# The splits of the hidden values and of the weights in joint pieces, in another order on three engines, with the second weights loaded into a stage

## What was changed

The hi, lo and raw tiles of the hidden blocks become slots of shared tiles, so that T3 with T1, T2 with T4, and B21 with B22 are split by one `high` and one `low` each (B11 stays alone). Weight blocks are split several at a time (`w1_highs`, `w1_lows`: 2, 3 and 2 blocks; `wd_high`, `wd_low`, `wd_sum`: both units of the pair in one instruction; `half_high`, `half_low`: all seven blocks). The raw second weights A11, S3 and A22 are loaded into a stage at place 5 of the round before, instead of over the old ones at places 0 and 1. In `moe_step` of the three engines the calls stand in another order. The cut diff (layouts, semaphore names and the ends of the loops left out):

```diff
+PARTS = 4
+PART_OF = {O_B11: 0, O_T3: 1, O_T1: 1, O_T2: 2, O_T4: 2, O_B21: 3, O_B22: 3}
+
+H_PLACES = [O_B11, O_B21, O_B22, O_T3, O_T1, O_T2, O_T4]
+
+
+WD_SPLITS = 6
+WD_COUNT = {O_A11: 1, O_S3: 2, O_A22: 3, O_S2: 4, O_S1: 5, O_S4: 5, O_A12: 6}
+WD_SUMS = {O_S3: 1, O_S1: 2, O_S2: 3, O_S4: 4}
...
+        def load_stage(hf):
+
             if hf:
-                sp.wait_ge(dn_done, NPROD * (TP * hf - 1) + DN_COUNT[o])
+                sp.wait_ge(wd_ready, WD_SPLITS * (hf - 1) + WD_COUNT[O_S2])
+            if hf > SPLIT_FIRST:
+                sp.wait_ge(half_kept, 32 * min(2 * (hf - SPLIT_FIRST), 2 * KC))
             for j in range(2):
-                src = stream[stream_row(2 * hf + j, 2 + row)]
-                sp.dma_start(wd_raw[j][:, o, :], src[:, col * WW:(col + 1) * WW]).then_inc(wd_loaded[o], 16)
+                sp.dma_start(stage[1 if hf else 0][:, j, 0:2, :],
+                             stream[stream_row(2 * hf + j, 2)].rearrange("p (h n) -> p h n", h=2))\
+                    .then_inc(wd_loaded, 16)
+                sp.dma_start(stage[1 if hf else 0][:, j, 2, :], stream[stream_row(2 * hf + j, 3)][:, WW:2 * WW])\
+                    .then_inc(wd_loaded, 16)
+
+        def load_a12(hf):
+            if hf:
+                sp.wait_ge(dn_done, NPROD * (TP * hf - 1) + DN_COUNT[O_A12])
+            for j in range(2):
+                sp.dma_start(wd_raw[:, j, O_A12, :], stream[stream_row(2 * hf + j, 3)][:, 0:WW])\
+                    .then_inc(a12_loaded, 16)
...
-                if place == 0 and s:
-                    load_wd(hf, O_A11)
-                    load_wd(hf, O_S3)
...
+                if place == 5 and hf + 1 < HALVES:
+                    load_stage(hf + 1)
...
+        def wd_sum(hf, o):
+            w = wd_raw
+            a, b, op = {O_S3: (staged(hf, None, O_A11), staged(hf, None, O_S3), ALU.subtract),
+                        O_S1: (staged(hf, None, O_S3), staged(hf, None, O_A22), ALU.add),
+                        O_S2: (w[:, :, O_S1, :], staged(hf, None, O_A11), ALU.subtract),
+                        O_S4: (w[:, :, O_A12, :], w[:, :, O_S2, :], ALU.subtract)}[o]
+            if o == O_S3:
+                pool.wait_ge(wd_loaded, 64 * (hf + 1))
+                if hf == 0:
+                    pool.wait_ge(logits_t_done, 4)
+                    pool.wait_ge(x_kept[1], 16 * 2 * NPROD)
             if o == O_S2:
-                pool.wait_ge(wd_summed, 8 * hf + 3 * j + 1)
+                pool.wait_ge(wd_summed, 4 * hf + WD_SUMS[O_S1])
             if o == O_S4:
-                pool.wait_ge(wd_summed, 8 * hf + 6)
-            if hf and o != O_S3:
+                pool.wait_ge(a12_loaded, 32 * (hf + 1))
+                pool.wait_ge(wd_summed, 4 * hf + WD_SUMS[O_S2])
+            if hf:
                 pool.wait_ge(dn_done, NPROD * (TP * hf - 1) + DN_COUNT[o])
-            nc.gpsimd.tensor_tensor(w[:, o, :], w[:, a, :], w[:, b, :], op).then_inc(wd_summed, 1)
+            nc.gpsimd.tensor_tensor(w[:, :, o, :], a, b, op).then_inc(wd_summed, 1)
...
+            if place == 1:
+                if hf == 0:
+                    wd_sum(hf, O_S3)
+                wd_sum(hf, O_S1)
+                wd_sum(hf, O_S2)
             if place == 2:
-                for j in range(2):
-                    wd_sum(hf, j, O_S4)
-            scale(s, O_B22)
-            if place == 1:
-                for j in range(2):
-                    for o in (O_S1, O_S3, O_S2):
-                        wd_sum(hf, j, o)
+                wd_sum(hf, O_S4)
             if split_at(s) is not None:
                 for k in range(4):
                     half_sum(split_at(s), k)
+            scale(s, O_B22)
+            if place == 0 and s:
+                wd_sum(hf, O_S3)
             scale_first(s)
...
+        def w1_highs(u, first, end):
+
+            if first == 0:
+                act.wait_ge(w1_loaded[u % 2], 32 * (u // 2 + 1))
+            else:
+                act.wait_ge(w1_summed, 4 * u + 4)
+            nc.scalar.activation(w1_hi[u % 2][:, first:end, :], w1_raw[u % 2][:, first:end, :], ACT.Copy)\
+                .then_inc(w1_hi_done, end - first)
+
         def wd_high(hf, o):
-            for j in range(2):
-                if o in wd_loaded and o != O_S3:
-                    act.wait_ge(wd_loaded[o], 32 * (hf + 1))
+
+            n = slice(O_S1, O_S4 + 1) if o == O_S1 else slice(o, o + 1)
+            if o in (O_A11, O_A22):
+                act.wait_ge(wd_loaded, 64 * (hf + 1))
+                if hf:
+                    act.wait_ge(dn_done, NPROD * (TP * hf - 1) + DN_COUNT[o])
+                elif o == O_A11:
+                    act.wait_ge(logits_t_done, 4)
+                    act.wait_ge(x_kept[1], 16 * 2 * NPROD)
+                src = staged(hf, None, o)
+                dst = wd_hi[:, :, o, :]
+            else:
+                if o == O_A12:
+                    act.wait_ge(a12_loaded, 32 * (hf + 1))
                 else:
-                    act.wait_ge(wd_summed, 8 * hf + (7 + j if o == O_S4 else 3 * j + {O_S1: 1, O_S3: 2, O_S2: 3}[o]))
-                nc.scalar.activation(wd_hi[j][:, o, :], wd_raw[j][:, o, :], ACT.Copy).then_inc(wd_hi_done, 1)
-
-        def half_high(i, o):
-            if o == 0:
-                act.wait_ge(half_summed, 4 * i + 4)
-                if i:
-                    act.wait_ge(half_kept, 32 * i)
-            nc.scalar.activation(half_hi[:, o, :], half_raw[:, o, :], ACT.Copy).then_inc(half_hi_done, 1)
+                    act.wait_ge(wd_summed, 4 * hf + WD_SUMS[O_S4 if o == O_S1 else o])
+                src, dst = wd_raw[:, :, n, :], wd_hi[:, :, n, :]
+            nc.scalar.activation(dst, src, ACT.Copy).then_inc(wd_hi_done, 1)
+
+        def half_high(i):
+            act.wait_ge(half_summed, 4 * i + 4)
+            if i:
+                act.wait_ge(half_kept, 32 * i)
+            nc.scalar.activation(half_hi[:], half_raw[:], ACT.Copy).then_inc(half_hi_done, 1)
...
+        def high(s, n):
+
+            act.wait_ge(h_summed, NPROD * s + SUM_COUNT[(O_B11, O_T3, O_T4, O_B21)[n]])
+            hi, _, src = hidden_of(s, (O_B11, O_T3, O_T2, O_B21)[n])
+            nc.scalar.activation(hi, src, ACT.Copy).then_inc(h_hi_done[n], 1)
...
-            if s:
-                relu(s - 1, O_B21)
-                high(s - 1, O_T1)
-                high(s - 1, O_T3)
             snap(s, 0)
             if s == 1:
                 x_high(2, 3)
                 x_high(2, 4)
+            relu(s, O_B11)
             if s:
-                high(s - 1, O_T2)
-                high(s - 1, O_B21)
+                high(s - 1, 2)
             snap(s, 1)
             if s == 1:
                 x_high(2, 5)
                 x_high(2, 6)
-            relu(s, O_B11)
+            high(s, 0)
             if s:
-                high(s - 1, O_T4)
-            high(s, O_B11)
+                high(s - 1, 3)
             if next_unit is not None:
-                w1_high(next_unit, O_A11)
-                w1_high(next_unit, O_A12)
+                w1_highs(next_unit, 0, 2)
             if place == 1:
-                wd_high(hf, O_A11)
-            if place == 2:
-                wd_high(hf, O_S2)
-                wd_high(hf, O_A22)
+                if hf == 0:
+                    wd_high(hf, O_A11)
+                wd_high(hf, O_S3)
             snap(s, 2)
             if s == 0:
                 for o in range(3):
                     x_high(2, o)
             relu(s, O_B22)
-            high(s, O_B22)
             if next_unit is not None:
-                for o in range(2, NPROD):
-                    w1_high(next_unit, o)
+                w1_highs(next_unit, 2, 5)
+                w1_highs(next_unit, 5, 7)
+            if place == 0 and s:
+                wd_high(hf, O_A11)
             if place == 1:
-                wd_high(hf, O_S3)
+                wd_high(hf, O_A22)
+                wd_high(hf, O_S2)
             if place == 2:
                 wd_high(hf, O_S1)
-                wd_high(hf, O_S4)
                 wd_high(hf, O_A12)
             if split_at(s) is not None:
-                for o in range(NPROD):
-                    half_high(split_at(s), o)
+                half_high(split_at(s))
             if s == 4:
                 act.wait_ge(shift_ready, 1)
                 nc.scalar.activation(plan[:], plan[:], ACT.Exp, bias=top[:, 3:4]).then_inc(plan_exp, 1)
@@ -1123,6 +1182,8 @@
             if s == SQUARES[0]:
                 for c in range(4):
                     square(0, c)
+            high(s, 1)
+            relu(s, O_B21)
...
+        def w1_lows(u, first, end):
+            if first == 0:
                 dve.wait_ge(w1_summed, 4 * u + 4)
+            dve.wait_ge(w1_hi_done, NPROD * u + end)
+            j, n = u % 2, slice(first, end)
+            nc.vector.tensor_tensor(w1_lo[j][:, n, :], w1_raw[j][:, n, :], w1_hi[j][:, n, :].bitcast(fp32),
+                                    ALU.subtract).then_inc(w1_ready, end - first)
 
         def wd_low(hf, o):
```

(125 more changed lines are left out.)

71 lines of the change are left out of this document (19 added, 52 removed).

## The program it belongs to

```python
def _moe_ref(x, w_gate, w1, w2):              # N, D, E, F = 2304, 512, 8, 1024
    P = np.exp(x @ w_gate - (x @ w_gate).max())
    for _ in range(8):                        # Sinkhorn
        P /= P.sum(1, keepdims=True) + 1e-09
        P /= P.sum(0, keepdims=True) + 1e-09
        P *= N / E
    out = np.zeros((N, D), dtype=np.float32)
    for e in range(E):
        h = np.maximum(x @ w1[e], 0.0)
        out += P[:, e:e + 1] * (h @ w2[e])
    return out

def _moe2_ref(x, w_gate, w_val, w_out, rms_g):  # d_ff 1536
    xn = x / np.sqrt(np.mean(x * x, axis=-1, keepdims=True) + 1e-06) * rms_g
    g = xn @ w_gate
    return g * (1.0 / (1.0 + np.exp(-g))) * (xn @ w_val) @ w_out

def reference(...):
    x = attention(q, k, v)                    # 4 x 8 heads, 576 positions, masked (local, strided)
    return _moe2_ref(_moe_ref(x, ...), ...)
```

## Where the time went without the edit

| what | value |
|---|---|
| median of 3 runs | 2349.69 us |
| profiled execution, its own time | 2350.74 us |
| its span | 2348.9 us |
| PE busy | 2079.3 us, 89% |
| PEld busy | 1978.3 us, 84% |
| DVE busy | 1752.1 us, 75% |
| POOL busy | 1112.5 us, 47% |
| ACT busy | 982.8 us, 42% |
| mean granted clock of PE | 0.952 |
| DMA | 453.20 MB, mean 193 GB/s |

### Its profile

The page is one execution under the profiler, slowest core; times in us unless marked ns, Lnnn a source line. Parts: engine busy times, 40 slices in busy tenths (PEclk is TensorE's granted clock), DMA queues, the critical chain, the costliest instruction groups (busy, mean ns, idle before and its releaser), DMA issues.

```text
span 2348.9 us, 34064 instructions
## 1 busy us (share of the span) xinstructions
PE 2079.3 (89%) x11451; PEld 1978.3 (84%) x11451; DVE 1752.1 (75%) x2750; ACT 982.8 (42%) x2314; POOL 1112.5 (47%) x1126
## 2 busy tenths in 40 slices
PE   9988887988888888888888888888888889999999
PEld 7888786988888888888888888888888878989998
DVE  6667877777777787777777777778777677677666
ACT  5543333444444444444444444444444433334332
POOL 2965466655555655555555655555655431020000
PEclk9999998989999999999999999999999899999999
DMA  6765364656665756657475666575755244554453
GB/s 201 255 257 181 129 218 148 202 182 217 201 209 184 239 161 233 196 189 247 153 240 181 213 203 210 187 234 162 236 191 191 95 144 148 184 198 179 180 208 133
DMA packets 253053, 453.20 MB, mean 193 GB/s; under 512 B 19808, under 2 KB 138192, under 8 KB 252880
## 3 DMA queue, kind: packets, MB, share of 16 engines
q1 hardware_dynamic: 252880, 451.02, 57.5%
HBM read 407.62 MB, written 43.33 MB: 192 GB/s over the span
## 4 chain that ended last, share of the span: by engine, by line
PE 45%; DVE 25%; POOL 13%; issue 10%; ACT 7%; DVEq 0%; POOLq 0%; DMA 0%; SPq 0%; ACTq 0%
PE ps L1680 15%; PE ps L1681 14%; PE ps L1682 13%; DVE acct L1303 4%; DVE hs_lo L1339 4%; DVE w_lo L1221 4%; DVE hs_raw L1312 3%; ACT hs_hi L1011 3%; DVE half_lo L1236 3%; DVE wd_lo L1231 3%; POOL w_raw L758 2%; POOL hs_raw L803 2%; POOL wd_raw L772 2%; POOL hs_raw L793 2%; ACT hs_raw L1007 2%
## 5 line engine op out<-in xcount | busy, mean ns | idle before, releaser
L1680 PE MATMUL ps<-x_hi,w_hi 128*128 128x384 f32 x1344 | 472.8, 352 | 122.5 <-ACT hs_raw L995 122.5
L1680 PE MATMUL ps<-hs_hi,wd_hi 128*128 128x384 f32 x1344 | 477.4, 355 | 113.2 <-issue 54.2
L1339 DVE TENSOR_TENSOR hs_lo<-hs_raw,hs_hi 128x384 fp32r<-128x384 f32 x672 | 478.4, 741 | 132.6 <-ACT hs_hi L1011 78.9
L793 POOL TENSOR_TENSOR hs_raw<-hs_raw,plan_b 128x384 f32<-128x384 f32 x252 | 263.6, 1046 | 644.7 <-ACT hs_raw L1007 615.1
L1681 PE MATMUL ps<-hs_lo,wd_hi 128*128 128x384 f32 x1344 | 469.1, 349 | 0.0
L1682 PE MATMUL ps<-hs_hi,wd_lo 128*128 128x384 f32 x1344 | 469.1, 349 | 0.0
L1011 ACT ACTIVATE hs_hi<-hs_raw 128x384 fp32r<-128x384 f32 x672 | 334.0, 517 | 313.9 <-POOL hs_raw L793 181.0
L1682 PE MATMUL ps<-x_hi,w_lo 128*128 128x384 f32 x1344 | 464.8, 346 | 0.0
L1681 PE MATMUL ps<-x_lo,w_hi 128*128 128x384 f32 x1344 | 463.9, 345 | 0.0
L803 POOL TENSOR_TENSOR hs_raw<-hs_raw,hs_raw 128x384 f32<-128x384 f32 x384 | 430.4, 1141 | 34.6 <-DVE hs_raw L1330 14.6
L1680 PEld LDWEIGHTS ps<-x_hi,w_hi 128*128 128x128 f32 x1344 | 266.4, 198 | 144.5 <-ACT hs_raw L995 144.2
(11 more groups left out here) (158 smaller groups left out, 2930.7 us busy)
## 6 DMA issues: line engine op xcount, KB each, us to landing
x_hi<-kept_xh SPq DMA_DIRECT2D x329, 384.0 KB, 3.7
x_lo<-kept_xl SPq DMA_DIRECT2D x329, 384.0 KB, 5.0
w_raw<-stream SPq DMA_DIRECT2D x64, 256.0 KB, 6.0
wd_raw<-stream SPq DMA_DIRECT2D x128, 128.0 KB, 3.9
plan_b<-kept_plan SPq DMA_DIRECT2D x42, 384.0 KB, 7.1
wb_hi<-kept_hi SPq DMA_DIRECT2D x18, 896.0 KB, 4.6
wb_lo<-kept_lo SPq DMA_DIRECT2D x18, 896.0 KB, 6.4
wa_hi<-kept_hi SPq DMA_DIRECT2D x17, 896.0 KB, 4.6
```

The lines of the kernel that those rows point to most:

```text
L793: ins = nc.gpsimd.tensor_tensor(v, v, plan_at(s, 0 if o != O_B22 else 1), ALU.mult)
L1339: nc.vector.tensor_tensor(h_part(hs_lo, s, o), h_part(hs_raw, s, o), h_part(hs_hi, s, o).bitcast(fp32), ALU.subtract).then_inc(h_ready, 1)
L1680: nc.tensor.matmul(out_ap, a_hi, b_hi, start=first, stop=False, **free)
```

## Timing with the edit

Run time went down by 4.8%.

The changed kernel took 2237.05 us (2236.16 to 2238.4, 3 runs) against 2349.69 us: ratio 0.9522, 95% interval 0.95 to 0.9543. That is 112.6 us less, in the range forecast, but only 55% of the 205 us worked out.

What follows compares the result with a forecast made beforehand. TensorE was taken to set the pace of the 96 expert steps, idling at step ends. About 13 of 22 us a round, 16 times, gave 205 us off 2349.69 us: predicted 2145 us, range 2065 to 2245 us.

Steps and rivals of the forecast that it cites:

- the 205 us worked out: Expected gain over the run: about 13 of the 22 us a round come back, 16 times.
- TensorE sets the pace but stands still at the ends of steps: In the 96 expert steps, a six-step round takes 109.4 us, where its 504 matmuls would take 87 us at full clock.
- the missing 22 us: Per round of six expert steps: about 15 us of TensorE waiting and about 7 us of matmuls at a lower clock.
- The change puts VectorE's last add ahead of the late weights, and the waits go: Late in a step, 3.42 us of five weight blocks and a gather preceded the add that the next step hangs on.
- Joint pieces save some 18 us of VectorE a round, but that is off the path by itself: VectorE: pairs save about 1.1 us a step, weights and halves some 12 us a round; keeps late work from spilling over.
- On GpSimd the weight sums no longer stand between the last scaling and the sums T1 and T3: GpSimd's order in a step: weight sums leave the way to T1 and T3; no size of its own given.
- The stage takes the load of the second weights out of places 0 and 1: Loads at places 0 and 1 of a round: the second weights' load leaves them; no size of its own given.
- The feared way: Pair ready only with its later block, ScalarE's copy held behind: 0.3 us a step net loss, about 2380 us; slower 0.05.

## Afterwards

### Why the prediction was right in direction and range, and the gain half of what was worked out

The main cause of the 112.6 us (2349.69 to 2237.05 us) is the joint pieces: two to seven blocks split by one instruction of ScalarE and one of VectorE. With all of them taken apart again, and the new orders and the stage kept, the kernel took 2358.82 us, 1.0036 times the kernel before (1.002 to 1.0051). So all the rest of the change together brought nothing, taken with the joint release of the readers, which that kernel keeps. That nothing is itself a sum: with the pieces apart and VectorE's late weights ahead of the add again the kernel took 2296.18 us, so the rest without that order brings some 54 us, and that order takes some 63 us away. With the pairs of hidden blocks alone apart it took 2297.18 us: some 60 us belong to the pairs, some 62 us to weights and halves. These figures hold inside the changed kernel; the joint pieces alone in the kernel before were not tried.

- *TensorE sets the pace but stands still at the ends of steps; of the missing 22 us of a 109.4 us round some 13 come back.* The reading held. The round fell to 101.3 us: waits from 14.7 to 10.5 us, and the granted clock rose from 0.95 to 1.00, with 2.05 us as the longest wait left in it. What came back is about half waits (4.2 us) and half matmuls at the higher clock (3.9 us), though only the waits were touched. The forecast of 13 us a round was mis-sized: it was 8.1 us.
- *The change puts VectorE's last add ahead of the late weights, and the waits go.* This step failed as the carrier of the gain. Alone, in the kernel before, the move took the time to 2260.93 us, 87 us less. But within the changed kernel, putting the weights ahead of the add again took it from 2237.05 to 2205.08 us. The prediction looked at the one add that the weights delayed and not at the work that they would delay from their new place, the low parts and gathers with which the next step begins, nor at the readers of the weights themselves. With the weights behind the add TensorE waited 44.9 us for the gathers and 25.8 us for the low parts of the first weights, with them ahead 18.7 and 0.8 us. From C12 to the next step's first add VectorE took 8.1 us with the weights behind, 6.9 us with them ahead.
- *Joint pieces save some 18 us of VectorE a round, but that is off the path by itself.* Both halves missed. They were worth more than the whole gain in time, and VectorE's busy time fell by 147 us, 9 us a round. A pair took 1157 ns for two times 741 ns, 0.33 us saved where 0.38 us was assumed; with the single block B11 slower (891 for 741 ns) and instructions that overlap, the hidden blocks saved 59.9 us of busy time, 3.7 us a round, not 6.6. Weights and halves saved 5.6 us a round ((162.4 - 127.6) + (131.3 - 115.2) + (85.0 - 45.7) = 90 us over 16 rounds), not 12, a figure for which the prediction gave no working. VectorE was 75% busy over the span, but its instructions are links of chains over several engines (copy, add, relu, scaling, sums, high, low), in which each link waits for the one before, so a shorter link can shorten the chain. The chain that ended last shows it: VectorE was 25% of it before, 11% after. A share of busy time under 100% did not mean that it was off the path.
- *On GpSimd the weight sums no longer stand between the last scaling and the sums T1 and T3.* Right in sign and small. With the old order on GpSimd the kernel took 2253.94 us, 17 us more. The 3.45 us wait at the end of place 1 stayed away in that run, so this order was not what removed it.
- *The stage takes the load of the second weights out of places 0 and 1.* It does so for A11, S3 and A22, but the prediction did not ask what the load stands ahead of. Its wait for the stored half blocks the queue at place 5, the activations start late, and the last first weights land 11.34 us after issue. With the stage load behind the activations the kernel took 2191.12 us, 46 us less than as made. GpSimd's wait for those weights fell from 84.9 to 30.3 us (13.5 us before the change).
- *The feared way, that a pair releases its readers too late and the time rises to 2380 us,* did not come: the time fell. The 60 us that the pairs are worth compare one instruction with two under the same late release; what late release costs by itself was not tried.

With both flaws mended, weights ahead of the add and stage load behind the activations, the kernel took 2160.46 us, close to the 2145 us forecast. That is luck as far as the reason goes: VectorE's late order, which the prediction gave as the reason, costs time in this kernel. What the stage gives by itself was not tried.

Left open in part: why the move of the weights behind the add gains 87 us in the kernel before and costs 32 us in the changed one. It is not the length of the weights, since with all pieces apart it cost some 63 us (2358.82 against 2296.18 us), and not the blocked queue, since its cost (31 us, 2191.12 against 2160.46) stayed once the stage load was moved. TensorE's waits over the run show where the balance lies. In the kernel before, the move took 111 us of waits for ScalarE's copy away (122.5 to 11.3) and 41 us of waits for low parts of the hidden blocks (46.1 to 5.5), and added 96 us of waits for gathers (12.9 to 108.7). In the changed kernel it took only 26 us of the first (83.7 to 57.9) and 13 us of the second (21.5 to 8.9), and added 26 us for the gathers, 25 us for the first weights and 16 us for the activations (3.3 to 19.0). Why the other parts of the change had already made the first two smaller is not isolated; the pairwise order of the low parts at the start of a step is one candidate.

### What to carry to other kernels

When four engines hand the same block around, price an instruction by the chain that it is a link of and not by the engine's busy share, and try joining small elementwise instructions as well as reordering them: here the joining was worth 122 us (2358.82 against 2237.05 us). When a piece of work is moved behind an urgent one, list what then stands behind it, and who reads the moved work itself. A load moved early on an in-order queue must not bring a wait of its own to the head of the queue: here its place, with the same bytes, was worth 46 us.

### What the runs showed of the hardware

GpSimd's instructions of unchanged shape got slower as VectorE's got longer: scaling with the plan 1046 to 1205 ns, T sums 1141 to 1199 ns, sums of first weights 810 to 921 ns, sums of halves 462 to 639 ns:

```profile
L845 POOL TENSOR_TENSOR h_raw<-h_raw,h_raw 128x384 f32<-128x384 f32 x384 | 452.2, 1199 | 54.7 <-DVE h_raw L1392 28.9
L835 POOL TENSOR_TENSOR h_raw<-h_raw,plan_b 128x384 f32<-128x384 f32 x252 | 303.6, 1205 | 277.0 <-ACT h_raw L1071 234.4
```

With all pieces apart they were back at 1063 and 1113 ns for scaling and T sums, in the same orders, but the sums of the first weights stayed at 868 ns and those of the halves at 600 ns. And with the pieces joint and only VectorE's weights put ahead of the add, the T sums took 1330 ns. So the length of VectorE's instructions is a part of it, and what runs beside what is another. The Trainium skill, page "SBUF — State Buffer", section "Who interferes with whom", has VectorE instructions with two SBUF inputs and GpSimd instructions that read SBUF exclude each other for a whole instruction; the trace agrees as far as these means go, and no run here shows a single block by itself. So a joint piece saves VectorE's time and gives a part back on GpSimd.

The Trainium skill, page "VectorE: DVE Perf Modes", section "The TRN2 errata — SBUF-src ops pay a fixed extra latency per instruction", puts an fp32 tensor_tensor at (N+151)/0.96 ns; estimates by that page are 557 ns for 384 and 957 ns for 768 columns. The trace has 964 ns for the 768 columns of the activations' low parts, and 741 and 1157 ns for the hidden blocks, which run beside GpSimd. The measured saving of a pair, 325 ns, is thus more than the 157 ns of the page's fixed part.

TensorE's granted clock was 0.66 and 0.52 in the 5 us slices from 1025 and 1045 us before, behind waits of 3.32 and 3.45 us:

```profile
1025.09 0.44 PE L1680 MATMUL ps<-x_hi,w_hi 128*128 128x384 f32 x1 [3.32 <-ACT hs_raw L995]
1043.93 0.66 PE L1680 MATMUL ps<-hs_hi,wd_hi 128*128 128x384 f32 x1 [3.45 <-issue]
```

It stayed 1.00 in every 5 us slice of the round shown after, whose longest wait was 2.05 us (1.00 is its 2.4 GHz level). About half of what a round gained (3.9 of 8.1 us, by what the waits leave over) came back in this way.
